# Reordering the first batch and the layer-norm statistics of a fused attention, expert and MLP chain

**Trace summary.** One profiled execution on the slowest core, in us unless ns is written; L12 is line 12 of the kernel. 1 busy time (PEld: TensorE's weight loads), 2 busy tenths in 40 slices (PEclk: granted clock), 3 DMA queues, 4 the chain that ended last, 5 costly groups with the idle time before them and its releaser, 6 DMA issues.

```text
span 847.3 us, 16871 instructions
## 1 busy us (share of the span) xinstructions
PE 810.5 (96%) x6637; PEld 725.8 (86%) x6637; DVE 490.8 (58%) x1289; ACT 363.2 (43%) x827; POOL 187.0 (22%) x243
## 2 busy tenths in 40 slices
PE   7998899999999899999999999999999989998998
PEld 4787788988889798988989889898889979898896
DVE  1667744486545855478534875458553585547740
ACT  1556613464235632455234552355423563255521
POOL 1401424013320223102330032401232023310220
PEclk9999999999999999999999999999999999999999
DMA  9800178040040303130040300504014000100001
GB/s 276 217 2 2 25 176 205 2 113 1 15 105 2 113 1 73 53 85 30 1 97 22 113 2 8 118 2 113 2 29 91 2 2 1 44 26 1 2 1 63
DMA packets 117406, 47.29 MB, mean 56 GB/s; under 512 B 94352, under 2 KB 110736, under 8 KB 117328
## 3 DMA queue, kind: packets, MB, share of 16 engines
q1 hardware_dynamic: 117328, 46.21, 21.8%
HBM read 35.19 MB, written 9.44 MB: 53 GB/s over the span
## 4 chain that ended last, share of the span: by engine, by line
PE 62%; DVE 17%; ACT 11%; issue 5%; POOL 2%; DMA 1%; SPq 1%; DVEq 0%; ACTq 0%; POOLq 0%
PE w L1022 26%; PE t L1022 19%; PE t L1165 4%; ACT probs L691 3%; DVE squares L863 3%; PE t L1083 2%; ACT staged L691 2%; PE w L1053 2%; DVE w L806 2%; PE t L1173 2%; PE w L1120 2%; DVE bn L834 2%; PE t L1068 1%; PE w L1232 1%; ACT work L700 1%
## 5 line engine op out<-in xcount | busy, mean ns | idle before, releaser
L1022 PE MATMUL w<-wout_s,big 128*128 128x512 f32 x432 | 108.1, 399 | 1.3 <-DVE big L849 0.5
L1022 PE MATMUL t<-big,wqk_s 128*128 128x288 f32 x768 | 105.3, 296 | 0.2 <-issue 0.2
L1022 PE MATMUL w<-wsgT_s,big 128*128 128x288 f32 x768 | 105.4, 292 | 0.0
L1022 PEld LDWEIGHTS t<-big,wqk_s 128*128 128x128 f32 x768 | 102.5, 188 | 0.4 <-issue 0.4
L1022 PEld LDWEIGHTS w<-wsgT_s,big 128*128 128x128 f32 x768 | 102.0, 188 | 0.0
L1022 PEld LDWEIGHTS w<-wout_s,big 128*128 128x128 f32 x432 | 79.6, 188 | 20.0 <-DVE big L849 2.9
L806 DVE CUSTOM_DVE_ANT_0 w<-w,causal 128x64 f32<-128x64 f32 (+4 forms) x160 | 75.3, 516 | 34.1 <-PE w L1053 33.3
L588 POOL TENSOR_TENSOR yT<-squares,yT 128x256 fp32r<-128x256 f32 (+1 forms) x32 | 22.4, 700 | 318.7 <-ACT yT L705 318.7
L1022 PE MATMUL t<-wv_s,big 128*128 128x260 f32 x480 | 65.3, 287 | 7.4 <-ACT work L700 6.2
L719 ACT ACTIVATE big<-work 128x576 fp32r<-128x576 f32 x32 | 21.9, 686 | 109.0 <-POOL work L615 94.1
L1022 PEld LDWEIGHTS t<-wv_s,big 128*128 128x128 f32 x480 | 59.6, 188 | 10.4 <-issue 9.3
(11 more groups left out here) (120 smaller groups left out, 1379.4 us busy)
## 6 DMA issues: line engine op xcount, KB each, us to landing
kin<-in_k_dram SPq DMA_DIRECT2D x8, 1024.0 KB, 6.4
vin<-in_v_dram SPq DMA_DIRECT2D x8, 1024.0 KB, 8.7
out_dram<-work SPq DMA_DIRECT2D x32, 256.0 KB, 2.1
qin<-in_q_dram SPq DMA_DIRECT2D x112, 72.0 KB, 2.4
staged_win<-in_moe_w_in_dram SPq DMA_DIRECT2D x4, 512.0 KB, 5.2
vin<-in_moe_w_sg_dram SPq DMA_DIRECT2D x4, 288.0 KB, 4.2
kin<-in_k_dram SPq DMA_DIRECT2D x8, 128.0 KB, 2.8
vin<-in_v_dram SPq DMA_DIRECT2D x8, 128.0 KB, 6.7
```

Of the source, the lines that this page charges most:

```text
L1022: last = nc.tensor.matmul(o, stationary(hs, c), mv(hm, c), start=c == of[0] and p == 0, stop=c == of[-1] and p == len(PASSES) - 1)
```

**Old kernel.**

| | before |
|---|---|
| median of 3 runs | 851.6 us |
| profiled execution | 849.1 us, its span 847.3 us |
| TensorE (PE) busy | 810.5 us (96%) |
| VectorE (DVE) busy | 490.8 us (58%) |
| ScalarE (ACT) busy | 363.2 us (43%) |
| GpSimd (POOL) busy | 187.0 us (22%) |
| granted TensorE clock, mean | 0.998 |
| chain that ended last | PE 62%, DVE 17%, ACT 11%, issue 5%, POOL 2% |

**Task.**

```python
# B, S, D = 8, 576, 512; 8 heads of 64; E = 4 experts, 2 chosen; float32
kv  = einsum('bhsd,bhse->bhde', k, v)                  # the state
out = einsum('bhsd,bhde->bhse', q, kv)
x   = out / sqrt(mean(out*out, -1) + 1e-6) * g_norm    # heads joined: B, S, D
# experts: gate logits x @ w_gate, the 2 best of 4, softmax over them
for e in range(E):
    a  = softmax(causal(0.125 * (x @ wq[e]) @ (x @ wk[e]).T))
    y += gate[e] * (a @ (x @ wv[e]) @ wo[e])
# MLP with spatial gating
h  = gelu_tanh(y @ w_in);  u, v = split(h)
vn = (v - mean(v)) / sqrt(var(v) + 1e-6) * g_ln
vs = einsum('ts,bsd->btd', w_sg, vn) + b_sg
return y + (u * vs) @ w_out
```

**Change tried.** In the first batch the w_sg transposes and the splitting of w_out move from the MLP and mixing stages into attention, most of them among the value tiles (v); the state of the next batch moves from behind the mixing to its common place in attention; v 4 stands behind values(1) as in the other batches. The lows of wqk1, wqk3 and wo are subtracted by GpSimd; the highs of wqk1 and wqk3 are made in part -1. The load of the next k and v is issued ahead of that of q. In every batch: values(0) stands ahead of scale 2; the copy of the state out of PSUM is done by ScalarE; the layer-norm statistics become units of their own (norm), and those of tiles 0 and 1 stand behind values(3) and the copies of T 4, where they stood ahead of both.

```diff
--- before.py
+++ after.py
@@ -77,7 +77,7 @@
 
     FIRST = [("woT", 0), ("woT", 1), ("w2", 0), ("w2", 1)] + [("kv", c) for c in range(DC)]
     FIRST += [("qT", 0), ("qT", 1), ("qT", 2), ("o", 0), ("qT", 3), ("o", 1), ("qT", 4), ("o", 2),
-              ("o", 3), ("w2", 2), ("x", 0), ("o", 4), ("x", 1), ("x", 2), ("split", "wqk0"), ("split", "wqk2"), ("w2", 3), ("x", 3), ("x", 4)]
+              ("o", 3), ("w2", 2), ("x", 0), ("o", 4), ("x", 1), ("x", 2), ("split", "wqk0"), ("split", "wqk2"), ("split", "wqk1"), ("split", "wqk3"), ("w2", 3), ("x", 3), ("x", 4)]
     FIRST_SLOT = {("kv", 0): "t3", ("qT", 0): "t0", ("qT", 1): "t1", ("qT", 2): "t2", ("o", 0): "t3", ("qT", 3): "t0",
                   ("o", 1): "t1", ("qT", 4): "t2", ("o", 2): "t0", ("o", 3): "t2", ("x", 0): "t1", ("o", 4): "t3",
                   ("x", 1): "t0", ("x", 2): "t1", ("x", 3): "t2", ("x", 4): "t3"}
@@ -108,30 +108,25 @@
         def late(*units):
             return list(units) if first else []
 
-        plan = [("qk", (0, 0))] + late(("split", "wqk1")) + [("qk", (EP, 0))] + late(("split", "wqk3"))
-        plan += [("qk", (1, 0))] + late(("split", "wv")) + [("qk", (EP + 1, 0))] + late(("w2e", 0))
-        plan += [("v", 0)] + late(("w2e", 1), ("v", 1), ("double", 0)) + tile_scores(0)
-        plan += ([("v", 2)] if first else [("v", 1), ("v", 2)]) + tile_scores(1) + [("v", 3)]
-        plan += [("ranks", 0), ("g_exp", 0), ("weights", 0), ("qk", (0, 1)), ("scale", 0), ("qk", (EP, 1)), ("scale", 1),
-                 ("qk", (1, 1))] + late(("split", "wo")) + [("qk", (EP + 1, 1)), ("T", 0), ("T", 1)]
-        plan += copies(0, 0) + copies(1, 0, 1) + tile_scores(2) + ([("v", 4)] if first or last else [])
-        plan += [("scale", 2)] + values(0) + ([] if first or last else KV)
+        plan = [("qk", (0, 0))] + late(("split", "wv")) + [("qk", (EP, 0))] + late(("w2e", 0))
+        plan += [("qk", (1, 0))] + late(("w2e", 1), ("double", 0), ("wout", 0)) + [("qk", (EP + 1, 0))] + late(("wout", 1))
+        plan += [("v", 0)] + tile_scores(0) + late(("wsgT", 0)) + [("v", 1)] + late(("wout", 2), ("wsgT", 1))
+        plan += [("v", 2)] + late(("wout", 3), ("wsgT", 2)) + tile_scores(1) + [("v", 3)] + late(("wsgT", 3))
+        plan += [("ranks", 0), ("g_exp", 0), ("weights", 0), ("qk", (0, 1)), ("scale", 0)] + late(("wsgT", 4))
+        plan += [("qk", (EP, 1)), ("scale", 1)] + late(("wsgR", 0)) + [("qk", (1, 1))] + late(("split", "wo"))
+        plan += [("qk", (EP + 1, 1)), ("T", 0), ("T", 1)]
+        plan += copies(0, 0) + copies(1, 0, 1) + tile_scores(2) + ([("v", 4)] if last else [])
+        plan += values(0) + [("scale", 2)] + ([] if last else KV)
         plan += [("s", 6), ("s", 7), ("T", 2), ("exp", 6)] + copies(2, 0) + [("exp", 7)] + copies(2, 1, 2) + [("scale", 3)] + values(1)
-        plan += late(("wsgT", 0)) + ([] if first or last else [("v", 4)])
+        plan += ([] if last else [("v", 4)])
         plan += [("s", N - 2), ("T", 3)] + copies(3, 0) + [("exp", N - 2)] + copies(3, 1, 2, 3) + [("ranks", 1), ("g_exp", 1)]
         return plan + values(2) + [("s", N - 1), ("exp", N - 1)]
 
 
-    def mlp(first):
-
-        def late(*units):
-            return list(units) if first else []
-
-        plan = [("h", 0), ("weights", 1), ("scale", NT - 1), ("h", 1), ("gelu", 0), ("gelu", 1)] + values(3)
-        plan += [("T", 4)] + copies(4, 0, 1, 2) + late(("wsgT", 1)) + [("h", 2), ("pv", N - 2), ("pv", N - 1), ("gelu", 2), ("h", 3),
-                 ("y_mul", NT - 1), ("yhi", NT - 1), ("gelu", 3)] + late(("wsgT", 2))
-        return plan + [("u_half", 0), ("h", 4), ("gelu", 4)]
-
+    MLP = [("h", 0), ("weights", 1), ("scale", NT - 1), ("h", 1), ("gelu", 0), ("gelu", 1)] + values(3)
+    MLP += [("T", 4)] + copies(4, 0, 1, 2) + [("norm", 0), ("h", 2), ("pv", N - 2), ("pv", N - 1), ("norm", 1), ("gelu", 2), ("h", 3),
+                                              ("y_mul", NT - 1), ("yhi", NT - 1), ("norm", 2), ("gelu", 3), ("norm", 3),
+                                              ("u_half", 0), ("h", 4), ("gelu", 4), ("norm", 4)]
     MIX = [("u", m) for m in range(FC)] + [("vs", 0), ("vs", 1), ("turn", 0), ("vs", 2), ("turn", 1), ("turn", 2), ("vs", 3), ("turn", 3)]
 
     MIXED = [("out_y", 0), ("out_y", 1), ("o", 0), ("out_g", 0), ("o", 1), ("out_g", 1), ("o", 2), ("x", 0),
@@ -148,11 +143,9 @@
 
     VHAT_AFTER = {("gelu", 2): 0, ("gelu", 3): 1, ("gelu", 4): 2, ("u", 0): 3, ("u", 1): 4}
     QK_NTH = {j: r for r, j in enumerate(j for kind, j in attention(False, False) if kind == "qk")}
-    LATE_U = {0: [("wsgT", 3)], 1: [("wsgT", 4), ("wout", 0)], 2: [("wsgR", 0), ("wout", 1)], 3: [("wout", 2), ("wout", 3)]}
-    MIX_FIRST = [x for m in range(FC) for x in [("u", m)] + LATE_U[m]] + MIX[FC:] + KV
-    PLAN = {-1: FIRST, 0: attention(True, False) + mlp(True) + MIX_FIRST + MIXED_ONE}
-    PLAN.update({b: attention(False, False) + mlp(False) + MIX + (MIXED if b % 2 else MIXED_ONE) for b in range(1, B - 1)})
-    PLAN[B - 1] = attention(False, True) + mlp(False) + [x for x in MIX if x[0] != "turn"] + [x for x in MIXED if x[0] in ("out_y", "out_g")]
+    PLAN = {-1: FIRST, 0: attention(True, False) + MLP + MIX + MIXED_ONE}
+    PLAN.update({b: attention(False, False) + MLP + MIX + (MIXED if b % 2 else MIXED_ONE) for b in range(1, B - 1)})
+    PLAN[B - 1] = attention(False, True) + MLP + [x for x in MIX if x[0] != "turn"] + [x for x in MIXED if x[0] in ("out_y", "out_g")]
     PREPARED = [x for part in (-1, 0) for x in PLAN[part] if x[0] in ("split", "w2e", "wsgT", "wsgR", "wout")]
 
     SLOT = {("qk", (0, 0)): "t0", ("qk", (EP, 0)): "t1", ("qk", (1, 0)): "t2", ("qk", (EP + 1, 0)): "t3",
@@ -160,8 +153,8 @@
             ("qk", (0, 1)): "t0", ("qk", (EP, 1)): "t1", ("qk", (1, 1)): "t2", ("qk", (EP + 1, 1)): "t3",
             ("h", 0): "t3", ("h", 1): "t0", ("h", 2): "t3", ("h", 3): "t1", ("h", 4): "t2", ("kv", 0): "t3"}
     SLOT[("v", 4)] = "t1"
-    SLOT_FIRST = {**SLOT, ("wsgT", 0): "t1", ("wsgT", 1): "t1", ("wsgT", 2): "t3", ("wsgT", 3): "t0", ("wsgT", 4): "t1",
-                  ("wsgR", 0): "t3", ("v", 4): "t3"}
+    SLOT_FIRST = {**SLOT, ("v", 1): "t2", ("v", 2): "t0", ("v", 3): "t2", ("wsgT", 0): "t1", ("wsgT", 1): "t3", ("wsgT", 2): "t1",
+                  ("wsgT", 3): "t3", ("wsgT", 4): "t1", ("wsgR", 0): "t3", ("qk", (EP, 1)): "t2", ("qk", (1, 1)): "t1"}
     SLOT_LAST = {**SLOT, ("v", 4): "t3"}
 
 
@@ -201,7 +194,7 @@
                 if j % 2 == 0:
                     got.append((("y", j // 2), Y_SLOT[j // 2]))
             elif kind in ("split", "double", "exp", "scale", "gelu", "wout", "w2e", "yhi", "turn", "T_copy", "y_mul", "ranks",
-                          "g_exp", "weights"):
+                          "g_exp", "weights", "norm"):
                 pass
             elif kind == "w2":
                 if j == 0:
@@ -322,7 +315,7 @@
         big2_padded = sem("big2_padded")
         pool_step = sem("pool_step")
         w_hi = sem("w_hi")
-        wqk_lo = sem("wqk_lo")
+        wqk_lo = [sem("wqk_lo_0"), sem("wqk_lo_1")]
         wv_lo = sem("wv_lo")
         wo_lo = sem("wo_lo")
         wout_lo = sem("wout_lo")
@@ -393,7 +386,8 @@
         wqk_flat = staged_wqk[:, :].rearrange("p (c n) -> p c n", c=DC)
         split_w = {"wo": (wo_s, wo_st, "wo", wo_lo), "wv": (wv_s, wv_st, "wv", wv_lo)}
         for m in range(2 * EP):
-            split_w[f"wqk{m}"] = (wqk_s[:, :, :, P * m:P * (m + 1)], wqk_flat[:, :, P * m:P * (m + 1)], "wqk", wqk_lo)
+            split_w[f"wqk{m}"] = (wqk_s[:, :, :, P * m:P * (m + 1)], wqk_flat[:, :, P * m:P * (m + 1)], "wqk", wqk_lo[m % EP])
+        LOW_ON_POOL = ("wqk1", "wqk3", "wo")
         n_loads = {"wo": 1, "wqk": 2 * DC, "wv": DC + 1}
 
         k_main = kin[:, 0:4 * D].rearrange("p (h n) -> p h n", h=H)
@@ -503,11 +497,11 @@
             u.wait_full(sp, -1, ("qT", NT - 1))
             sp.dma_start(wsg_st[4][0:S - 4 * P, PAD:SP], w_sg[4 * P:S, :]).then_inc(w_loaded["wsg"], 16)
 
+            sp.wait_ge(wout_lo, FC)
             u.wait_full(sp, 0, ("wsgR", 0))
+            sp.wait_ge(vin_padded, 1)
+            load_kv(1)
             load_q_blocks(1)
-            sp.wait_ge(vin_padded, 1)
-            sp.wait_ge(wout_lo, FC)
-            load_kv(1)
             for i in range(B - 2):
 
                 u.wait_full(sp, i, ("kv", 0))
@@ -570,16 +564,19 @@
                                                 ALU.pow).then_inc(rms_ready, 1)
                     elif kind == "double":
 
+                        u.wait_full(pool, -1, ("w2", EP - 1))
+                        nc.gpsimd.memset(as_f32(big2[:, :, :, 0:PAD].rearrange("p s c n -> p (s c) n")),
+                                         0.0).then_inc(big2_padded, 1)
                         pool.wait_ge(w_loaded["wsg"], 5 * 16)
                         x = vin[:, 0:4 * SP].rearrange("p (t n) -> p t n", t=4)
                         nc.gpsimd.tensor_copy(x[:, :, 0:PAD], x[:, :, PAD:2 * PAD])
```

(30 more changed lines are left out.)

**Estimate beforehand.** The prediction took TensorE (PE) to bound the kernel, with 810.5 of 847.3 us in matmuls. From 851.6 us it took 8 (statistics), 2.5 (tile 2's copy) and 3 (first batch), giving 838.1 us, range 831 to 846.

**Effect.** Faster: a run takes 1.6% less time than it did.

| | before | changed |
|---|---|---|
| median | 852.02 us (4 runs, 849.25 to 853.38) | 838.39 us (4 runs, 837.30 to 839.62) |
| ratio to before, 95% interval | | 0.984 [0.9822, 0.9858] |
| profiled execution | 849.1 us, span 847.3 us | 838.38 us, span 836.6 us |
| PE busy | 810.5 us | 812.7 us |
| span less PE busy | 36.8 us | 23.9 us |

The change saves 13.6 us by the medians and 10.7 us by the two profiled spans. The traces share the 10.7 us as 146.28 - 143.74 = 2.5 us up to the second batch and 8.2 us in the seven batches behind it.

The account below looks back on a forecast made before the run.

Parts of the forecast that it names:

- two steady terms: PE's recurring waits for copies of turned weights: 8 us back for the last tile's, 2.5 us for tile 2's.
- PE's idle time is what could shrink: Whole kernel: 810.5 of 847.3 us are matmuls, none removed, so only the other 36.8 us can shrink.
- the pair: Tile 2's weight copy, late behind VectorE's state copy: moving that to ScalarE recovers half the 5.2 us wait, 2.5 us.
- The statistics behind the copies: Last tile's weight copy: y can start some 2 us earlier, saving 1.0 us in each of 8 batches, 8 us.
- The slack: Later layer-norm normalising: claimed to have slack behind the u matmuls, though little; no size given.
- The first batch: Preparation spread among value tiles, GpSimd taking three lows: about 3 us, with late k and v loads taking some back.
- The way it could have ended slower: First attention stalled over 5 us by k and v, steady waits moved to u matmuls: 855 us; slower by over 0.5%, 0.05.

**Why the prediction held, and where its terms were wrong.**

The kernel was forecast at 838 us (831 to 846) and took 838.4 us. The way was right: waits of PE go, its matmuls stay. That the sum came within 0.4 us is luck, because its two steady terms were wrong in opposite directions.

**PE's idle time is what could shrink.** Right: PE's busy time stayed (810.5 to 812.7 us) and the span less that time fell from 36.8 to 23.9 us.

**Main cause: the pair of edits that brings VectorE sooner to the maxima of the fourth score tile.** Values 0 now stand ahead of scale 2, so their product fills time in which VectorE was idle, and ScalarE copies the state. Before, PE waited 1.01 us in the second batch for the copy of tile 2's turned weights, ahead of v 4. With this pair alone undone the kernel took 844.8 us against 838.4, 6.4 us more with intervals that do not meet, and the wait was back (5.1 us in 5 times from 180 us on, and 1.00 us in the second batch). The prediction gave the pair 2.5 us, half of the wait of 5.2 us that its rows showed, looking at the state's copy alone. The mechanism was right and the term mis-sized: the whole wait went, 6.2 us with the one of the second batch, and the trace behind the first batch is 6.5 us shorter for it. The unit order, of which the prediction said nothing, had a part: with the copy given back to VectorE and the order kept, only 2.5 of the 6.5 us were lost. What the copy on ScalarE would do with the old order was not run; by an estimate from the traces it would have removed most of the wait by itself too, so the two edits overlap.

**The statistics behind the copies.** The prediction gave them 8 us, 1.0 us in each of 8 batches, and held that the later normalising "has slack behind the u matmuls, though little". The 8 us were too many from the start, more than the whole of the wait that they were to shorten, 7.8 us in seven batches. The first half of the mechanism was right: the wait of 1.31 us for tile 4's copy went, and came back (7.5 us in 7 times) with the statistics put ahead again. The slack was not there. From PE's start on the last values to its start on the last u group took 10.34 us before and 11.19 us after, and 10.35 us with the statistics ahead again, so 0.85 us of each batch's gain was given back. With the statistics put ahead again and all else kept, the trace behind the first batch grew by just 0.7 us over seven batches; without the pair of edits, the move was worth 701.0 - 699.3 = 1.7 us. Both are net of a scatter of their own size: in these two comparisons the spatial matmuls, which no edit touches, took 1.3 and 2.2 us longer in the kernel with the late statistics. The profile before had said that slack was missing: PE already waited 0.16 us for ScalarE's gelu ahead of the last u group, in all seven batches. A wait so small and so regular is here a second chain that ends just behind the first.

**What gave the 0.85 us back.** The visible new wait, 0.57 us for GpSimd's low part of y ahead of h 3, has a plain reason: GpSimd works its units in order, and its two steps for tiles 0 and 1, which now wait for the late statistics, stood ahead of that low part. By the Trainium skill ("TensorE: Matmul & The Clock Gate", section "Architectural detail: the array is 16× 32×32, not 1× 128×128") the queues of ScalarE, VectorE and GpSimd are strictly first in, first out; this trace agrees, with the low part at 191.19 us, right behind the power of tile 1 at 190.58. But with those steps moved and the wait gone, the distance was 11.19 us still and the time 837.1 us, not to be told from 838.4: PE waited 0.60 and 0.17 us for ScalarE's gelu instead. The limit was VectorE's chain of statistics and normalising. The change had also put the statistics of tile 2 behind y 4, past 0.64 us in which VectorE had nothing to do. With them back ahead of y 4 as well, the distance was about 10.6 us and the time 834.7 us. By the traces this is shown: the part behind the first batch is 3.6 us shorter, where three kernels that differ only in the first batch or in GpSimd's steps agree within 0.6 us (692.3 to 692.9). By the medians alone, 2.4 us with overlapping intervals, it is not. The 0.25 us that are left of the 0.85 stay open.

**The first batch.** Forecast 3 us net, with the k and v loads perhaps late. Measured: with the first batch alone in its old order the kernel took 840.9 us, 2.5 us more, intervals overlapping at their edge. So the size held as far as the medians tell. The traces say less: the second batch starts at 147.39 us with the old order, at 143.74 us in the changed kernel, and anywhere from 140.6 to 146.0 us in the five other kernels with the new order. The v load came late as feared: PE waited 2.9 us for it. A second wait was not foreseen, 2.3 us for VectorE's low part of the last w_sg tile, whose PSUM slot the next projection needed and which VectorE did only behind the gates and a scale.

**The account.** The runs give 6.4 us to the pair, 2.5 us to the first batch, and 0.7 to 1.7 us by the traces (3.0 us by a median whose extra lies ahead of the second batch) to the statistics: 9.6 to 10.6 us. The traces differ by 10.7 us in all, the medians by 13.6 us, and both kernels scatter by 2 to 4 us, so some 3 us of the median are not assigned.

**The way it could have ended slower** asked for a stall of over 5 us by the k and v transfer in the first attention and the steady waits moving to the u matmuls. Both happened in part: the transfer stalled PE for 2.9 us, with 1.2 us of half clock behind it, though 1.9 us of waiting for v had been there before, and 0.85 of the 1.31 us moved to the MLP stage. Neither was enough against the pair.

**What to carry to other kernels.**

A wait of a tenth or two that comes back in every iteration can mark the point where a second chain meets the first with no slack; a gain upstream of it is then worth only what that chain allows, so price the second chain before counting the first wait as won. When a step is pushed back in one engine's order, look for every other engine that walks the same list: it too will hold back all that stands behind the moved step. And where two edits feed the same wait, undoing one of them does not price it: here one alone brought back 2.5 us and both 6.5 us.

**What was not expected of the hardware.**

**Half clock after short idles.** In the first batch of the changed kernel the granted clock fell while PE waited for v. Windows of 2 us (length, busy by engine, clock, DMA share, GB/s):

```profile
66.00:68.00 2.00, 0.00 (x0) 0.00 (x0) 1.63 (x7) 1.61 (x7) 0.31 (x1) 0.90 1.20 275
68.00:70.00 2.00, 1.64 (x30) 1.64 (x32) 0.69 (x1) 0.00 (x0) 0.42 (x1) 0.50 0.85 135
70.00:72.00 2.00, 2.00 (x56) 1.96 (x52) 0.00 (x0) 0.00 (x0) 0.00 (x0) 0.75 0.46 71
```

The matmuls of the state there and in the second batch, in the timeline:

```profile
68.36 3.74 PE L1153 MATMUL t<-vin,kin 128*64 128x64 f32 x80 [2.87 <-DMA vin<-in_v_dram]
...
167.07 2.50 PE L1153 MATMUL t<-vin,kin 128*64 128x64 f32 x80
```

0.50 is the level of 1.2 GHz. After an idle of 2.87 us the 80 matmuls took 3.74 us in place of 2.50, 1.2 us on top of the wait; after 3.67 us (statistics ahead) and 3.19 us (GpSimd's steps moved) they took 4.53 us; after 2.98 us (first batch in its old order) 3.42 us. After 0.99 to 1.92 us, in the kernel before and three others, they took 2.55 us, at full clock. So in these four traces a late load cost its wait and 0.9 to 2.0 us in the matmuls that had waited. The Trainium skill ("TensorE: Matmul & The Clock Gate", section "Part 1: The HAM clock gate (the "warmup" mystery)") has the throttled clock as the default and activity as what releases it; the rows agree with that, from 0.50 at 68 to 70 us back to 1.00 at 72 to 74 us.

**The same idle, with and without half clock.** Ahead of the v load, PE waits 2.3 us for the low part of w_sg in all six kernels with the new first batch. The 24 projection matmuls behind it in the changed kernel, and then with GpSimd's steps moved and norm 2 ahead of y 4, where the code up to that point is the same:

```profile
59.09 3.43 PE L1025 MATMUL t<-big,wqk_s 128*128 128x288 f32 x24 [2.30 <-DVE wsgT_s L909]
```

```profile
58.94 4.93 PE L1025 MATMUL t<-big,wqk_s 128*128 128x288 f32 x24 [2.31 <-DVE wsgT_s L909]
```

Three of the six took 3.43 us and three 4.93 to 4.96 us, with a granted clock of 0.50 to 0.60 in the window of 60 to 62 us. The three that ran slowly here then waited less for v (0.99 to 1.86 us) and kept the full clock behind it. So each of the six traces pays for half clock once, 1.2 to 2.6 us, at one of two places, and the code does not decide which; the kernel before pays nothing.

**The same load lands at different times.** From the issue of the first k transfer to the first matmul that needed v it took 10.9 us in the changed kernel (57.47 to 68.36) and 11.7 us with the statistics ahead (57.46 to 69.16), where the code up to that point is the same. With the clock behind it this moved the second batch's start by 2.0 of 2.3 us, and is perhaps much of the 2 to 4 us by which single runs of a kernel scatter here; that link was not tested.

**The spatial matmuls vary.** The 768 of them took 105.4 us before, 107.3 us in the changed kernel and 106.0 to 107.6 us in the other traces, with the full clock and no waits. No run tells why.
